# The sigmoid gate of a fused attention and MLP kernel: VectorE reads h from PSUM, and ScalarE's copy of h is removed

## The chip, the cores and the metric

The kernel runs on one core of a Trainium2 chip. The core has five engines with a queue each: TensorE (PE) for matrix products, VectorE (DVE), ScalarE (ACT), GpSimd (POOL) and SyncE (SP), which here only issues DMAs. SBUF is the working memory; PSUM holds the matrix products. The metric is the time of one execution on the device in microseconds (us), from which small differences cannot be told: runs of the kernel before lie between 1248.07 and 1251.84 us.

## What is computed

```python
# q, k, v: 4 batches x 8 heads x 576 tokens x 64
scores = (1/8) * q @ k.T
scores = where(scores >= 32nd largest of its row, scores, -1e9)
attn = softmax(scores) @ v              # -> x of 2304 tokens x 512
h = x @ w_in                            # w_in 512 x 2048
g = h * (1 / (1 + exp(-1.702 * h)))
x2 = g @ w_out                          # w_out 2048 x 512
h2 = ((x2 @ w1) * (x2 @ w2)) @ w3
out = h2 @ w_out2
```

The gate is computed as `(tanh(1.702/2 * h) + 1) * h`, with the factor 1/2 moved into the scale of x2.

## The kernel before

**Two phases.** The first phase does the attention and the first MLP in eight chunks of 288 tokens (half a batch). The second phase does the second MLP in blocks of 384 tokens. Only the first phase and its end are touched.

**Slots.** A chunk is walked in 18 slots, one attention tile (up to 128 query rows of 576 scores) for each. All engines have the same loop over the slots, and each does, in an order written out by hand, its own part of several tiles of different age. In slot s:

- PE transposes the probabilities of tile s-4, computes the scores of tile s+2, runs the slot's first MLP unit, weighs the values of tile s-4 (in about every second slot), and runs the slot's second unit.
- ACT evacuates the second unit of slot s-1, copies the transposed probabilities, copies the scores, takes the exponentials of tile s-2, makes `g_high` of the first unit of slot s-1, evacuates the first unit of slot s and makes `g_high` of the second unit of slot s-1.
- DVE searches the 32 largest scores of each row by four MAX8 and three MATCH_REPLACE8 over 576 columns, spread over two slots. Between them stand the gate of the first unit of slot s-1 (after the MAX8 of lines 914 and 928) and the gate of the second unit (after the MAX8 of lines 922 and 934), a small reciprocal and, for every second tile, `x_T_low` of tile s-5.
- POOL subtracts the penalty that masks the scores (L1114, `scores<-scores,penalty`), normalises the probabilities (L1139) and makes `g_low` (L1145).

**Units.** A chunk's MLP is 32 units of 12 matmuls each, for the chunk before the one whose attention is under way. Units 0 to 15 (called FF1 below) each make one 128x288 block of h in one of the two PSUM buffers `mp[0]`, `mp[1]` (`ff_ps` in the trace) in turn; units 16 to 31 (FF2) make the four blocks of x2, four units to a block, in the same two buffers. FF1 lies in slots 5 to 13 of a chunk, FF2 in slots 14 to 17 and 0 to 4 of the next. Slots 3, 7, 12 and 16 hold one unit, all others two.

**The gate of one block of h.** ACT writes `th = tanh(scale*h)` from PSUM (L793) and then `gf = 2**-25 * h` from PSUM (L796), which signals `h_copied`. DVE computes `gf = (th + 1) * gf` (L949) and signals `gate_done`. ACT rounds gf to fp16 as `g_high` (L805), POOL makes the rest as `g_low` (L1145). th and gf are rings of four blocks in SBUF. PE may write unit u of FF1 over unit u-2 once `h_copied` counts unit u-2 (line 642), and the first two blocks of x2 wait for the last two blocks of h in the same way.

**The scales.** V, w_in and w_out are scaled by powers of two found from their peaks, so that products fit fp16 (`make_scales`, lines 1003 to 1021); all use the one factor `TO_TOP`.

**The last chunk.** Its MLP units run after the attention is over. In slots 152 to 155 (FF1 slots of the last chunk) and later, ACT and DVE also split the second phase's weights into a high and a low part: at the end of ACT's slot `high_weights` (L827), at the end of DVE's slot `low_weights` (L1025), which waits for it. In slot 157 `high_x2` (L832) and `low_x2` (L1025) do so for the first block of x2.

Of the kernel before, what the change touches and what calls it, by code (L numbers as in the profile page):

```python
# [23 lines left out]
ALU = mybir.AluOpType  # L24
AXIS = mybir.AxisListType
ACT = mybir.ActivationFunctionType
# [5 lines left out]
CHUNK = S // 2  # L32
# [15 lines left out]
NU = 16  # L48
# [6 lines left out]
FF_RING = 4  # L55
# [29 lines left out]
PIECES = 8  # L85
PIECE = KD * FF1 // PIECES
TO_TOP = 2.0 ** -14
LEAST = 2.0 ** -100

GATE_SCALE = 2.0 ** -25  # L90
V_QUARTER = TOKENS * DM // P // 4


# [63 lines left out]
def wait(eng, sem, value):  # L157

    if not isinstance(value, int) or value > 0:
        eng.wait_ge(sem, value)  # L160
# [41 lines left out]
def block_of(u):  # L202

    return (u, True) if u < NU else (NU + (u - NU) // 4, (u - NU) % 4 == 3)


def build(nc, q_in, k_in, v_in, w_in_d, w_out_d, w1_d, w2_d, w3t_d, wo2_d, out_d, x2_d, w3o_d):
# [3 lines left out]
    def sb(name, shape, dtype, at=None):  # L211
        if at is None:
            at = place[0]
            place[0] += -(-int(np.prod(shape[1:])) * (2 if dtype is FP16 else 4) // 32) * 32
        pinned[name] = at
        return nc.alloc_sbuf_tensor_at(name, shape, dtype, offset=at)
# [16 lines left out]
    th = sb("tanh", [P, FF_RING, CHUNK], FP32)  # L233
    gf = sb("gate", [P, FF_RING, CHUNK], FP32)
# [12 lines left out]
    down = sb("down", [P, 3], FP32)  # L247
    scale = sb("scale", [P, 3], FP32)
    act_scales = sb("act_scales", [P, 2], FP32)
# [15 lines left out]
           for i, part in enumerate(("high", "low"))]  # L265
# [28 lines left out]
    mp = [nc.alloc_psum_tensor(f"ff_ps{i}", [P, 512], FP32) for i in range(2)]  # L294
    yp = [ps[:, 0, :], ps[:, 1, :], xq[0][:, :]]

    sem = nc.alloc_semaphore
# [17 lines left out]
    ff_done = sem("ff_done")  # L315
    passed_dve, passed_pool, passed_pe, passed_sp = (sem("passed_dve"), sem("passed_pool"), sem("passed_pe"),
                                                     sem("passed_sp"))
    h_copied, gate_done, g_high, g_low = sem("h_copied"), sem("gate_done"), sem("g_high"), sem("g_low")
    x2_copied, x2_stored = sem("x2_copied"), sem("x2_stored")
    stage_loaded = [sem("stage_loaded0"), sem("stage_loaded1")]  # L320
    w_high, w_low = sem("w_high"), sem("w_low")
# [30 lines left out]
    with nc.Block() as block:  # L352
# [180 lines left out]
        def _(pe):  # L533
# [85 lines left out]
            def three_products(out, stationary, moving, first, last_one):  # L619

                for n, (i, j) in enumerate(((0, 0), (0, 1), (1, 0))):
                    last = nc.tensor.matmul(out, stationary[i], moving[j], start=first and n == 0,  # L622
                                            stop=last_one and n == 2)
                return last

            def unit(c, u):
                blk, completes = block_of(u)
                if u == 0:

                    pe.wait_ge(xt_low, c.count(GROUPS, GROUPS))  # L630
                if c.reg is None and c.off == 0 and (u % 8 == 0 or u >= NU) and u < NU + 4:

                    for low in piece_low:
                        pe.wait_ge(low, u // 4 + 2 if u < NU else PIECES // 2 + u - NU + 1)

                if blk < 2:
                    if c.reg is None and c.off == 0:
                        pe.wait_ge(w3o_copied, WBLK - 1 + blk)
                    else:
                        pe.wait_ge(x2_copied, c.count(KD, blk - 1))  # L640
                elif blk < NU + 2:
                    pe.wait_ge(h_copied, c.count(NU, blk - 1))
                elif (u - NU) % 4 == 0:
                    pe.wait_ge(x2_copied, c.count(KD, blk - NU - 1))
                if u < NU:
                    for k in range(KD):
                        last = three_products(mp[blk % 2][:, 0:CHUNK], [w[:, k, u * P:(u + 1) * P] for w in w_in],
                                              [x[:, c.off % 2, k, :] for x in xt], k == 0, k == KD - 1)
                else:
                    m2, quarter = (u - NU) // 4, (u - NU) % 4  # L650
                    if m2 == 0:

                        pe.wait_ge(g_low, c.count(NU, 4 * quarter + 4))
                    for m in range(4 * quarter, 4 * quarter + 4):
                        last = three_products(mp[blk % 2][:, 0:CHUNK], [w[:, m, m2 * P:(m2 + 1) * P] for w in w_out],
                                              [g[:, m, :] for g in gt], m == 0, m == NU - 1)
                if completes:
                    last.then_inc(ff_done, 1)
# [63 lines left out]
        def _(act):  # L722
# [51 lines left out]
            def evacuate(c, u):  # L774

                blk, completes = block_of(u)
                if not completes:
                    return
                act.wait_ge(ff_done, c.count(BLOCKS, WBLK + blk + 1))
                src = mp[blk % 2][:, 0:CHUNK]  # L780
                if blk >= NU:
                    if blk == NU:

                        if c.reg is None and c.off == 0:
                            for stored in w3o_stored:
                                act.wait_ge(stored, 8 * WBLK)
                        act.wait_ge(x2_stored, c.count(16 * KD, 16))
                    act.activation(x2s[:, blk - NU, :], src, ACT.Copy, scale=act_scales[:, 1:2]
                                   ).then_inc(x2_copied, 1)
                else:  # L790

                    wait(act, gate_done, c.count(NU, blk + 1 - FF_RING))
                    act.activation(th[:, blk % FF_RING, :], src, ACT.Tanh, scale=act_scales[:, 0:1])  # L793

                    wait(act, g_low, c.count(NU, blk + 1 - FF_RING))
                    act.activation(gf[:, blk % FF_RING, :], src, ACT.Copy, scale=GATE_SCALE).then_inc(h_copied, 1)  # L796

            def high_gate(c, u):
                if u >= NU:
# [99 lines left out]
        def _(dve):  # L899
# [44 lines left out]
            def gate(c, u):  # L944

                if u >= NU:
                    return
                dve.wait_ge(h_copied, c.count(NU, u + 1))
                nc.vector.scalar_tensor_tensor(gf[:, u % FF_RING, :], th[:, u % FF_RING, :], 1.0, gf[:, u % FF_RING, :],  # L949
                                               ALU.add, ALU.mult).then_inc(gate_done, 1)  # L950

            def low_piece(i):
                dve.wait_ge(piece_high, i + 1)
# [27 lines left out]
            def chain(instruction):  # L981

                chained[0] += 1
                instruction.then_inc(peak_chain, 1)
                dve.wait_ge(peak_chain, chained[0])
# [17 lines left out]
            def make_scales(which, first, n):  # L1003

                dve.wait_ge(peak_read, first + n)
                values = peak[:, first:first + n]
                chain(nc.vector.tensor_scalar(values, values, LEAST, None, ALU.max))
                chain(nc.vector.tensor_scalar(values.bitcast(U32), values.bitcast(U32), 0x7F800000, None,
                                              ALU.bitwise_and))
                chain(nc.vector.tensor_scalar(down[:, first:first + n], values, TO_TOP, None, ALU.mult))  # L1010
                last = nc.vector.reciprocal(scale[:, first:first + n], down[:, first:first + n])
                if which == 0:
                    last.then_inc(v_scaled, 1)
                else:

                    chain(nc.vector.scalar_tensor_tensor(act_scales[:, 0:1], down[:, 0:1], 1.702 / 2, down[:, 1:2],
                                                         ALU.mult, ALU.mult))

                    chain(nc.vector.scalar_tensor_tensor(act_scales[:, 1:2], down[:, 0:1], 0.5 / GATE_SCALE,
                                                         down[:, 1:2], ALU.mult, ALU.mult))  # L1020
                    nc.vector.tensor_tensor(act_scales[:, 1:2], act_scales[:, 1:2], down[:, 2:3], ALU.mult
                                            ).then_inc(w_scaled, 1)
# [15 lines left out]
            def step(chunk):  # L1038
                for slot in slots(chunk):
# [4 lines left out]
                    for c, u in first_unit(old):  # L1044
                        gate(c, u)
# [10 lines left out]
                    for c, u in second_unit(old):  # L1056
                        gate(c, u)
                    if start == V_SCALE_SLOT:
                        read_peaks(0, 0, 1)
                        make_scales(0, 0, 1)  # L1060
                    search(new, 3)
                    if start == W_SCALE_SLOT:
                        make_scales(1, 1, 2)
# [130 lines left out]
```

## Time and profile before

| | us |
|---|---|
| median of three runs | 1249.68 (1248.07 to 1251.84) |
| the profiled execution | 1249.15 |
| its span, first to last instruction | 1246.9 |
| busy in the span: PE | 1090.3 (87%) |
| DVE | 939.3 (75%) |
| ACT | 668.4 (54%) |
| POOL | 488.6 (39%) |

The profile is of one execution. Its page gives busy times by engine, groups of instructions by line and tile, and in every group the idle time of the engine just before and what ended it. A windows view gives the busy time of each engine in a stretch, with the granted clock of PE (1.00 is 2.4 GHz, 0.50 is 1.2 GHz). A timeline lists single instructions by start and duration. The durations of neighbours on DVE and ACT overlap a little: an instruction's start is shown before the end of the one ahead of it. A wait is put down to the engine whose signal came last.

### The profile page before, as it was taken

To read this page: it belongs to the slowest core of one execution; us is meant where nothing else is said; L and a number is where in the kernel's file an instruction comes from. 1 tells how busy PE (TensorE), PEld (TensorE's weight loads), DVE (VectorE), ACT (ScalarE), POOL (GpSimd) and SP (SyncE) were. 2 spreads that over 40 slices of the span, in tenths; PEclk is the share of its full clock that TensorE was granted. 3 is DMA by queue.
4 is the path that set the end of the run, shared out by engine and by line. 5 is a ranking of instruction groups with operands and counts; after the bars stand their busy time and mean duration, and the time that the engine had idled before them with its cause. 6 is when DMAs were issued, how large, how long until landed. Compare 5 with 4: busy or idle time off the path is not lost.

```text
span 1246.9 us, 25714 instructions
## 1 busy us (share of the span) xinstructions
PE 1090.3 (87%) x8710; PEld 803.0 (64%) x8710; DVE 939.3 (75%) x1954; ACT 668.4 (54%) x1374; POOL 488.6 (39%) x714
## 2 busy tenths in 40 slices
PE   2599867798888989889879889978989999999998
PEld 0344344565665566556556556655769999999997
DVE  4999999999999999999999999999241321311302
ACT  2355577667766766766676776676562222222211
POOL 0333466655655655665565565566320000000000
PEclk9999999898999899899899999999999999999999
DMA  9933152321012031000202101000331001011000
GB/s 285 373 116 117 67 134 68 91 65 31 1 30 68 3 81 54 2 25 12 65 21 69 49 2 30 12 2 6 131 122 35 23 28 50 9 41 50 0 25 25
DMA packets 29866, 75.43 MB, mean 60 GB/s; under 512 B 2481, under 2 KB 14257, under 8 KB 27825
## 3 DMA queue, kind: packets, MB, share of 16 engines
q1 hardware_dynamic: 29744, 73.93, 19.1%
q8 instruction: 61, 1.00, 0.3%
q14 instruction: 61, 0.49, 0.1%
HBM read 62.39 MB, written 11.53 MB: 59 GB/s over the span
## 4 chain that ended last, share of the span: by engine, by line
DVE 39%; PE 28%; issue 27%; DVEq 2%; ACT 1%; DMA 1%; POOL 0%; SPq 0%; POOLq 0%; ACTq 0%
PE ff_ps L622 20%; DVE search L925 8%; PE scores_ps L622 5%; DVE search L919 5%; DVE top L922 5%; DVE search L931 5%; DVE top L914 4%; DVE gate L949 3%; PE x_T_ps L622 3%; DVE peaks L966 2%; DVEq L160 2%; DVE top L934 1%; DVE top L928 1%; DVE inverse_total L942 1%; DMA v_first_quarter<-v_rows_in 1%
## 5 line engine op out<-in xcount | busy, mean ns | idle before, releaser
L1114 POOL TENSOR_TENSOR scores<-scores,penalty 128x576 f32<-128x576 f32 x144 | 204.6, 1421 | 116.3 <-ACT penalty L743 116.2
L567 PE MATMUL probs_T_ps<-identity,scores 128*128 128x128 f32 x720 | 113.6, 291 | 117.6 <-POOL scores L1139 115.1
L1090 DVE TENSOR_TENSOR ab_T<-a_sb,ff_ps 128x384 f32<-128x384 f32 x48 | 26.6, 555 | 211.1 <-PE ff_ps L622 211.1
L567 PEld LDWEIGHTS probs_T_ps<-identity,scores 128*128 128x128 f32 x720 | 82.8, 146 | 157.4 <-POOL scores L1139 151.4
L743 ACT ACTIVATE penalty<-scores,edges 128x576 f32<-128x576 f32 x144 | 110.9, 770 | 127.2 <-POOL edges L1122 127.0
L1139 POOL TENSOR_SCALAR scores<-scores,inverse_total 128x576 f32<-128x576 f32 x144 | 121.1, 841 | 100.6 <-DVE inverse_total L942 100.6
L622 PE MATMUL ff_ps<-x_T_high,w_in_high 128*128 128x288 f16 x512 | 154.9, 303 | 2.9 <-ACT gate L796 2.9
L622 PE MATMUL ff_ps<-x_T_low,w_in_high 128*128 128x288 f16 x512 | 154.0, 301 | 0.0
L622 PE MATMUL ff_ps<-x_T_high,w_in_low 128*128 128x288 f16 x512 | 153.1, 299 | 0.0
L622 PE MATMUL ff_ps<-g_high,w_out_high 128*128 128x288 f16 x512 | 147.9, 289 | 1.0 <-POOL g_low L1145 1.0
L622 PE MATMUL ff_ps<-g_low,w_out_high 128*128 128x288 f16 x512 | 146.9, 287 | 0.0
L622 PE MATMUL ff_ps<-g_high,w_out_low 128*128 128x288 f16 x512 | 146.9, 287 | 0.0
L1145 POOL TENSOR_TENSOR g_low<-gate,g_high 128x288 f16<-128x288 f32 x128 | 103.5, 809 | 87.4 <-ACT g_high L805 87.4
L553 PE MATMUL scores_ps<-keys,queries 64*64 64x288 f32 (+1 forms) x1280 | 114.7, 466 | 21.4 <-DMA keys<-k_T 11.6
L752 ACT ACTIVATE scores<-scores,edges 128x576 f32<-128x576 f32 x144 | 112.5, 781 | 34.1 <-POOL scores L1114 34.0
L622 PE MATMUL ff_ps<-x_high,w_high 128*128 128x384 f32 x384 | 128.4, 334 | 0.9 <-issue 0.9
L622 PE MATMUL ff_ps<-x_high,w_low 128*128 128x384 f32 x384 | 128.3, 334 | 0.0
L622 PE MATMUL ff_ps<-x_low,w_high 128*128 128x384 f32 x384 | 128.3, 334 | 0.0
L591 PE MATMUL x_T_ps<-probs_T,v_rows 128*64 128x128 f32 (+1 forms) x1920 | 108.8, 264 | 9.2 <-ACT probs_T L761 7.7
L591 PEld LDWEIGHTS x_T_ps<-probs_T,v_rows 128*64 128x64 f32 x1920 | 92.0, 142 | 35.5 <-issue 35.5
L914 DVE MAX8 top<-scores 128x8 f32<-128x576 f32 x144 | 107.5, 747 | 2.1 <-issue 2.1
L922 DVE MAX8 top<-search 128x8 f32<-128x576 f32 x144 | 107.0, 743 | 0.0
(87 smaller groups left out, 2312.6 us busy)
## 6 DMA issues: line engine op xcount, KB each, us to landing
queries<-q_T SPq DMA_DIRECT2D x32, 288.0 KB, 4.3
keys<-k_T SPq DMA_DIRECT2D x16, 576.0 KB, 8.1
x_scratch<-x_out SPq DMA_DIRECT2D x32, 144.0 KB, 1.7
x_T<-x_scratch SPq DMA_DIRECT2D x6, 768.0 KB, 4.7
out<-y_out SPq DMA_DIRECT2D x18, 256.0 KB, 2.0
v_rows<-v_rows_in SPq DMA_DIRECT2D x8, 512.0 KB, 3.6
w_T<-w_T_in SPq DMA_DIRECT2D x1, 4096.0 KB, 40.4
whole_weight<-w_in SPq DMA_DIRECT2D x2, 2048.0 KB, 15.2
```

Source lines behind the costliest of these rows:

```text
L553: last = nc.tensor.matmul(ps[col:col + queries.stop - queries.start, half, 0:HALF], qx[rows, t.g, i, queries], kx[rows, t.g, i, half * HAL ...
L567: last = nc.tensor.transpose(ptp[:, j * P:(j + 1) * P], row[:, min(j * P, S - P):min((j + 1) * P, S)], ident[:, :])
L591: last = nc.tensor.matmul(out[odd * D:(odd + 1) * D, cols], vn[:, j, first:first + D], pt[:, tile.ring(2), j * P + queries.start:j * P + q ...
L622: last = nc.tensor.matmul(out, stationary[i], moving[j], start=first and n == 0, stop=last_one and n == 2)
L743: act.activation(pen[:, :], sc[:, t.ring(RING), :], ACT.Relu, bias=thr[:, r:r + 1], scale=-PENALTY).then_inc(pen_done, 1)
L752: act.activation(row, row, ACT.Exp, bias=negm[:, r:r + 1], scale=SCALE, accum_out=total[:, r:r + 1]).then_inc(exp_done, 1)
L914: nc.vector.max(tops[:, 0:8], row).then_inc(search_a, 1)
L922: nc.vector.max(tops[:, 8:16], rest).then_inc(search_a, 1)
L925: nc.vector.match_replace(rest, tops[:, 8:16], rest, FLOOR).then_inc(search_a, 1)
L1114: pool.tensor_tensor(row, row, pen[:, :], ALU.subtract).then_inc(masked_done, 1)
L1139: pool.tensor_scalar(row, row, rinv[:, r:r + 1], 1.0, ALU.mult, ALU.mult).then_inc(norm_done, 1)
L1145: pool.tensor_tensor(gt[1][:, u, :], gf[:, u % FF_RING, :], gt[0][:, u, :], ALU.subtract).then_inc(g_low, 1)
```

## The change

VectorE's gate takes h from PSUM instead of from ScalarE's copy in SBUF. The copy goes. ScalarE's tanh now signals VectorE (`tanh_done`), PE waits for `gate_done` instead of `h_copied` before it writes a buffer again, and the wait for `g_low` of the block four units earlier, which kept ScalarE from overwriting gf, moves to VectorE. The factor 2^-25 that the copy applied to h is taken up by the scales: V is scaled by 2^-3 and w_in by 1.0 in place of 2^-14 for both, so `make_scales` sets each scale by an instruction of its own.

```diff
 TO_TOP = 2.0 ** -14
+V_TO_TOP, W_IN_TO_TOP = 2.0 ** -3, 1.0
 LEAST = 2.0 ** -100
-GATE_SCALE = 2.0 ** -25
@@ PE, unit
                 elif blk < NU + 2:
-                    pe.wait_ge(h_copied, c.count(NU, blk - 1))
+                    pe.wait_ge(gate_done, c.count(NU, blk - 1))
@@ ACT, evacuate
                     wait(act, gate_done, c.count(NU, blk + 1 - FF_RING))
-                    act.activation(th[:, blk % FF_RING, :], src, ACT.Tanh, scale=act_scales[:, 0:1])
-                    wait(act, g_low, c.count(NU, blk + 1 - FF_RING))
-                    act.activation(gf[:, blk % FF_RING, :], src, ACT.Copy, scale=GATE_SCALE).then_inc(h_copied, 1)
+                    act.activation(th[:, blk % FF_RING, :], src, ACT.Tanh, scale=act_scales[:, 0:1]
+                                   ).then_inc(tanh_done, 1)
@@ DVE, gate
-                dve.wait_ge(h_copied, c.count(NU, u + 1))
-                nc.vector.scalar_tensor_tensor(gf[:, u % FF_RING, :], th[:, u % FF_RING, :], 1.0, gf[:, u % FF_RING, :],
-                                               ALU.add, ALU.mult).then_inc(gate_done, 1)
+                dve.wait_ge(tanh_done, c.count(NU, u + 1))
+                wait(dve, g_low, c.count(NU, u + 1 - FF_RING))
+                nc.vector.scalar_tensor_tensor(gf[:, u % FF_RING, :], th[:, u % FF_RING, :], 1.0,
+                                               mp[u % 2][:, 0:CHUNK], ALU.add, ALU.mult).then_inc(gate_done, 1)
@@ DVE, make_scales
-                chain(nc.vector.tensor_scalar(down[:, first:first + n], values, TO_TOP, None, ALU.mult))
+                for i, to_top in enumerate((V_TO_TOP, W_IN_TO_TOP, TO_TOP)[first:first + n]):
+                    chain(nc.vector.tensor_scalar(down[:, first + i:first + i + 1], values[:, i:i + 1], to_top, None,
+                                                  ALU.mult))
@@
-                    chain(nc.vector.scalar_tensor_tensor(act_scales[:, 1:2], down[:, 0:1], 0.5 / GATE_SCALE,
+                    chain(nc.vector.scalar_tensor_tensor(act_scales[:, 1:2], down[:, 0:1], 0.5,
```

## Rows read from the trace of the kernel before

**Rows 1.** Windows: length, busy PE, PEld, DVE, ACT, POOL, clock, DMA share, GB/s.

```profile
464.00:566.50 102.50, 91.00 (x877) 61.88 (x875) 102.50 (x226) 70.48 (x153) 58.93 (x89) 0.95 0.09 25
...
880.00:890.00 10.00, 10.00 (x103) 8.16 (x100) 0.70 (x3) 3.48 (x7) 1.79 (x4) 1.00 0.05 16
```

**Rows 2.** One wait of DVE from 170 to 880 us: total, times, longest.

```profile
DVE x_T_low L962 <- ACT x_T_high L772: 1.5, 1, 1.5
```

**Rows 3.** Windows of line 949 (the gate) alone: length, busy DVE, clock, DMA.

```profile
170.00:880.00 710.00, 88.58 (x112) 0.95 0.14 39
880.00:1247.00 367.00, 6.86 (x16) 1.00 0.13 46
```

**Rows 4.** Timeline, two gates of the fifth chunk: start us, duration us, instruction.

```profile
603.13 0.30 PE L622 MATMUL ff_ps<-x_T_high,w_in_high 128*128 128x288 f16 x1
...
603.78 1.41 POOL L1114 TENSOR_TENSOR scores<-scores,penalty 128x576 f32<-128x576 f32 x1 [1.13 <-ACT penalty L743]
...
604.28 1.22 DVE L949 SCALAR_TENSOR_TENSOR gate<-tanh,gate 128x288 f32<-128x288 f32 x1
...
606.68 0.73 POOL L1145 TENSOR_TENSOR g_low<-gate,g_high 128x288 f16<-128x288 f32 x1 [0.59 <-ACT g_high L805]
...
606.95 0.33 DVE L962 SCALAR_TENSOR_TENSOR x_T_low<-x_T_ps,scale,x_T_high 128x128 f16<-128x128 f32 x1
...
608.52 0.43 DVE L949 SCALAR_TENSOR_TENSOR gate<-tanh,gate 128x288 f32<-128x288 f32 x1
```

**Rows 5.** Groups by form, DVE and ACT: count, busy us, mean ns, idle before.

```profile
L1090 DVE TENSOR_TENSOR ab_T<-a_sb,ff_ps 128x384 f32<-128x384 f32 x48 | 26.6, 555 | 211.1 <-PE ff_ps L622 211.1
...
L962 DVE SCALAR_TENSOR_TENSOR x_T_low<-x_T_ps,scale,x_T_high 128x128 f16<-128x128 f32 x64 | 21.0, 328 | 9.4 <-ACT x_T_high L772 9.4
...
L962 DVE SCALAR_TENSOR_TENSOR x_T_low<-x_T_ps,scale,x_T_high 128x64 f16<-128x64 f32 x16 | 4.2, 261 | 0.0
...
L1010 DVE TENSOR_SCALAR down<-peak 128x2 f32<-128x2 f32 x1 | 0.2, 171 | 0.0
...
L796 ACT ACTIVATE gate<-ff_ps 128x288 f32<-128x288 f32 x128 | 52.6, 411 | 0.0
```

**Rows 6.** Timeline of a slot with two FF1 units in the fourth chunk.

```profile
423.78 0.30 PE L622 MATMUL ff_ps<-x_T_high,w_in_high 128*128 128x288 f16 x1
...
425.26 0.29 PE L622 MATMUL ff_ps<-x_T_high,w_in_high 128*128 128x288 f16 x1
...
428.85 0.77 PE L567 MATMUL probs_T_ps<-identity,scores 128*128 128x128 f32 x5 [1.95 <-POOL scores L1139]
...
429.18 0.43 DVE L949 SCALAR_TENSOR_TENSOR gate<-tanh,gate 128x288 f32<-128x288 f32 x1
```

**Rows 7.** Timeline of the last chunk's FF1, slots 153 and 154.

```profile
906.11 1.05 ACT L827 ACTIVATE w3o_high<-w_stage 128x1024 fp32r<-128x1024 f32 x1
...
907.20 1.23 DVE L1025 TENSOR_TENSOR w3o_low<-w_stage,w3o_high 128x1024 fp32r<-128x1024 f32 x1 [2.11 <-ACT w3o_high L827]
...
908.34 0.82 DVE L949 SCALAR_TENSOR_TENSOR gate<-tanh,gate 128x288 f32<-128x288 f32 x2
...
909.18 0.48 ACT L793 ACTIVATE tanh<-ff_ps,act_scales 128x288 f32<-128x288 f32 x1
909.56 0.40 ACT L796 ACTIVATE gate<-ff_ps 128x288 f32<-128x288 f32 x1
909.85 0.44 ACT L805 ACTIVATE g_high<-gate 128x288 f16<-128x288 f32 x1
910.18 1.05 ACT L827 ACTIVATE w3o_high<-w_stage 128x1024 fp32r<-128x1024 f32 x1
```

**Rows 8.** Timeline of the last chunk, slots 157 and 158, to its fourth FF2 unit.

```profile
919.65 1.48 ACT L832 ACTIVATE x_high<-x_T 128x1536 fp32r<-128x1536 f32 x1
...
921.16 1.76 DVE L1025 TENSOR_TENSOR x_low<-x_T,x_high 128x1536 fp32r<-128x1536 f32 x1 [2.57 <-ACT x_high L832]
...
925.41 0.28 PE L622 MATMUL ff_ps<-g_high,w_out_high 128*128 128x288 f16 x1 [1.01 <-POOL g_low L1145]
```

More of the change, by code:

```diff
@@ L317, in build @@
                                                      sem("passed_sp"))
-    h_copied, gate_done, g_high, g_low = sem("h_copied"), sem("gate_done"), sem("g_high"), sem("g_low")
+    tanh_done, gate_done, g_high, g_low = sem("tanh_done"), sem("gate_done"), sem("g_high"), sem("g_low")
     x2_copied, x2_stored = sem("x2_copied"), sem("x2_stored")
```

## The prediction

> **What bounds the kernel now.** I read the profile in four steps, from the whole to the single instruction.
>
> First the windows view, to see which engine sets which stretch. In the fourth to fifth chunk DVE is busy for 102.50 of 102.50 us while PE is busy for 91.00, and at 880 to 890 us it is the other way round: PE 10.00 of 10, DVE 0.70 [rows 1]. From about 30 us to 877 us the kernel is as long as DVE's work, a chunk taking 102.4 us; from there to the end it is as long as PE's. The mean clock of 0.95 in the chunk says that PE spent a tenth of it at 1.2 GHz, so its 91 us hold some 5 us of slow matmuls. PE has 11.5 us of idle time in a chunk. DVE waits for almost nothing: 1.5 us for ACT in 710 [rows 2].
>
> Second the busy time of the gate alone: 88.58 us for 112 gates before 880 us, 791 ns each, and 6.86 us for the last 16, 429 ns each [rows 3]. The same instruction costs 0.36 us more under the attention than after it.
>
> Third the timeline, to see why. The gate at 604.28 us takes 1.22 us, the one at 608.52 takes 0.43 [rows 4]. What differs is POOL: its penalty subtraction runs from 603.78 to 605.19, and the gate ends at 605.50, 0.31 us after it, which is 288 columns at some 1.05 ns, the slope of step 1. The gate stands still until POOL's instruction is over. In each slot the first gate stands where POOL does L1114; the second stands where POOL is free. The neighbour `x_T_low` at 606.95 is the counter-example: same operation, one input from PSUM, and it takes its usual 0.33 us (mean 328 ns, [rows 5]) in the middle of POOL's `g_low` at 606.68 to 607.41 [rows 4]. So it is a gate with both tensors in SBUF that waits for POOL.
>
> The rule behind that reading is in the Trainium skill, "SBUF — State Buffer", section "Who interferes with whom": a VectorE instruction with two SBUF inputs contends with a GpSimd instruction that reads SBUF, one with a single SBUF input does not. The trace agrees (1.22 against 0.33 us).
>
> **The change part by part.** All sums are made against the profiled execution, 1249.15 us (span 1246.9 and 2.25 around it); the median is 0.5 us more.
>
> *1. The gate, 112 times on DVE's full stretch.* After the change one input is in PSUM. Its price is not in the trace, but neighbours are. The same operation with a PSUM input takes 328 ns for 128 columns and 261 ns for 64 [rows 5]: 67 ns for 64 columns, so 160 more columns cost 168 ns and 288 columns 496 ns. A plain tensor_tensor with one PSUM input takes 555 ns for 384 columns [rows 5]; 96 fewer at the same slope make 455 ns. I take 495, since it is the same operation, and keep 455 as the lower end; the upper end is the gate as it is now, 791, if POOL still blocks it. 112 x 495 ns is 55.4 us, so 88.6 - 55.4 = 33.1 us go (37.6 with 455 ns). DVE has no idle time in this stretch, so all of it is on the path as long as DVE stays the bound.
>
> A rule of the skill speaks against the move: "Perfetto Trace Analysis", section "Optimizing Scalar/DVE Operations", puts the access overhead of VectorE at about 60 ns on SBUF and 125 ns on PSUM, and that of ScalarE lower on PSUM. As an estimate from that page the gate would cost 65 ns more, 430 to 495 ns, and 112 gates 7.3 us more. The row of the second gate and the slope above give the same 65 ns; it is the wait for POOL that outweighs them here.
>
> *2. ScalarE's copy.* 128 copies of 411 ns, 52.6 us of ACT [rows 5]. ACT is busy 70.48 of 102.50 us in a chunk [rows 1], so I count nothing while DVE is the bound; only in the last chunk does it stand in a chain (step 5).
>
> *3. PE's new wait.* Now a buffer is free when ACT has copied it; after the change when DVE's gate is done, and that is later, since the gates have fixed places in DVE's slot. Two sizes. The first unit of a slot: in the fifth chunk it starts at 603.13, the gate of two units before starts at 604.28 [rows 4] and would end at 604.78, so PE waits 1.65 us. The second unit: at 425.26 PE goes straight on from the first (start 423.78, 1.48 us a unit), and the gate it will have to wait for is the one at 429.18 [rows 6], so it slips by some 4 us, of which 1.95 us are idle time that PE has now anyway before the next transposes at 428.85 [rows 6]. A chunk has 9 slots with FF1 units; the pairs that bite are the first units of slots 6, 9 and 14 by up to 1.7 us, and the second units of slots 6, 9, 10 and 11, which then start when DVE is at the end of its slot. Behind a late unit wait PE's transposes and scores; who needs those? The scores are made two slots ahead of DVE's search, so a slip of 2 us is covered. ACT's evacuation of the second unit comes first in its slot and would hold up the copies behind it by about 1 us; the first thing DVE would feel is `x_T_low`, which now waits 1.5 us once [rows 2] and has about 3 us of slack by the order of the slots. Added up, I find 9 us of forced idle time of PE per chunk, against 11.5 us idle now, less the 4.7 us by which a chunk gets shorter (33.1 / 7), and more by some 3 us, since the modelled end of a unit (0.16 us beyond the 1.48) counts as busy before each of about 20 gaps: 9 us against 9.8. It just fits, and no longer where PE runs at 1.2 GHz. I count 4 us over all chunks, ends 0 and 21 (3 us in each of seven).
>
> *4. DVE's new wait for `g_low`.* It asks for the block four units earlier. In [rows 4] POOL makes `g_low` within about 4 us of a gate, and four units are two slots, some 12 us. Nothing; and queued behind it would be all of DVE's searches. The scales: one more instruction of about 0.17 us (the group of L1010 in [rows 5]), 0.2 us.
>
> *5. The last chunk.* Here the attention is over, DVE has idle time and the chain through the gate counts. Take T = 0 at the start of a weight split on ACT (906.11). DVE's half starts at +1.09, the gates at +2.23 [rows 7]. The first gate ends at +2.73, and only then may PE start the unit that the next tanh needs; its 12 matmuls take 11 x 0.123 + 0.29 = 1.64 us, so that tanh comes at about +4.5 in place of +3.07 (909.18). After it 0.29 us are saved, the copy's place between 909.56 and 909.85. The next split is then 5.2 us after the first, not 4.07 (910.18): 1.1 us for each of three such steps, 3.3 us. After the fourth split (914.25) comes the split of x2: tanh at +5.95, x_high (1.48 us) to +7.8, x_low, 1.68 us up to the gate's start, at +9.5, gate to +10.0, and then PE's first FF2 unit, which did not wait for this before. Three units on, PE is at +14.5; before, the fourth FF2 unit started at 925.41 [rows 8], +11.16. Another 3.3 us. Together 6.7 us, on PE's path, since PE is the bound from 877 us on. Ends 4 and 9.
>
> Sum: 1249.15 - 33.1 + 4.0 + 0.2 + 6.7 = 1227 us.
>
> **The rivals.**
>
> *PE sets the pace of part of a chunk.* The mechanism of step 3 at its upper end: PE's forced idle time does not fit, and 3 us of each chunk's gain go. 1249.15 - 33.1 + 21 + 6.9 = 1244. For it: step 3 fits by less than 1 us. Against: between the biting slots there are light ones (7, 12) that take a lag up.
>
> *PE becomes the bound, slower than before.* By step 3 PE's chunk is 91.0 - 3.2 us of work and 9 us of forced idle time, 96.8, against DVE's new 97.7. From there each us of PE at 1.2 GHz instead of 2.4 adds half a us to each chunk. If the new waits, which cut PE's work up, raise the time at 1.2 GHz from 10 to 25 us of a chunk (mean clock 0.88), PE needs 96.8 + 7.5 = 104.3 us, 6.6 more than DVE, and the kernel 1249.15 - 33.1 + 6.9 + 7 x 6.6 = 1269 us. It ends slower than before from 20 us of a chunk at 1.2 GHz. Against: in [rows 6] PE has an idle gap of 1.95 us in one piece now, and the new waits move such gaps rather than lengthen them.
>
> *The gate's excess isn't due to its operands.* Then each gate costs 65 ns more by the rows of step 1, 7.3 us, and the last chunk 6.7: 1263 us. Against: the two rows of DVE under POOL's instructions.
>
> *More than forecast.* Gate at 455 ns, no slip, the last chunk at 4: 1249.15 - 37.6 + 4.2 = 1216.
>
> **How the numbers follow.** Forecast 0.66, its own range 1219 to 1235 (step 1 and 5 at their ends, step 3 up to 10). PE in part 0.13. PE the bound 0.08. Excess stays 0.03. More than forecast 0.10. 1216 to 1246 holds the forecast, the upside and PE in part, 0.89 less what lies outside at both ends, about 0.82. A measurement tells 0.3% (3.7 us) from no change. Faster by more: forecast, upside and most of PE in part, 0.87. Slower by more: the two last but one, 0.10 with what PE in part may add. The rest, 0.03, within 0.3%.
>
> **What the profile would show.** Step 1: L949 at 450 to 500 ns with a maximum near its minimum, gates at the same length under L1114; a chunk of DVE at 97.7 us, still without idle time. Step 3: PE waits for DVE's gate at L622, in all some 60 us, and its wait for POOL at the transposes shrinks by a similar sum; the clock of a chunk stays near 0.95. If PE takes over, DVE's chunk shows idle time before `x_T_low` or before a gate. Step 5: the weight splits of the last chunk 5.2 us apart. What would make the forecast wrong: a clock of 0.90 in the chunks, or long gates under POOL.

## The result and the profile after

The changed kernel takes 1220.8 us (median, 1220.37 to 1221.08), the kernel before 1250.8 in the same comparison: a ratio of 0.976 with a 95% interval of 0.974 to 0.978. The forecast was 1227, in a range of 1216 to 1246. The profiled execution has a span of 1218.3 us; that of before had 1246.9, so 28.6 us are to be found.

The page's first part, the gate by windows (length, busy DVE, clock, DMA), a chunk by windows (columns as in [rows 1]) and the group of the gate:

```profile
PE 1070.4 (88%) x8710; PEld 799.1 (66%) x8710; DVE 898.6 (74%) x1955; ACT 645.7 (53%) x1246; POOL 469.8 (39%) x714
```

```profile
170.00:850.00 680.00, 48.56 (x112) 0.98 0.15 41
```

```profile
451.80:547.90 96.10, 86.02 (x877) 60.13 (x874) 96.10 (x226) 67.91 (x137) 57.04 (x88) 1.00 0.09 26
```

```profile
L949 DVE SCALAR_TENSOR_TENSOR gate<-tanh,ff_ps 128x288 f32<-128x288 f32 x128 | 55.3, 436 | 10.3 <-ACT tanh L793 10.3
```

The 112 gates of the stretch in which DVE is the bound take 48.56 us, not 88.58 [rows 3]: 40.0 us less. The chunk that [rows 1] shows (the fourth to fifth) takes 96.1 us, not 102.5 [rows 1], and DVE is still busy for all of it. The clock of that chunk is 1.00 where it was 0.95. The gate's minimum, median and maximum are in the view of its line:

```profile
L949 DVE SCALAR_TENSOR_TENSOR gate<-tanh,ff_ps x128: 424/433/455, 175.2 to 892.3; 128x288 f32<-128x288 f32 x128
```

Its two lengths have become one. The timeline shows it under POOL's penalty subtraction, as in [rows 4], where it took 1.22 us:

```profile
386.40 1.40 POOL L1116 TENSOR_TENSOR scores<-scores,penalty 128x576 f32<-128x576 f32 x1 [0.59 <-ACT penalty L743]
...
387.21 0.42 DVE L949 SCALAR_TENSOR_TENSOR gate<-tanh,ff_ps 128x288 f32<-128x288 f32 x1
```

Sorted by what POOL does when the gate starts: before, 61 of the 128 gates started under the penalty subtraction and took 1.08 us in the mean, and 60 started with POOL idle and took 0.44; after, 55 start under the subtraction, at a mean of 0.434 us, and 29 with POOL idle, at 0.442. The rest start under other instructions of POOL.

The waits (total, times, longest) show where PE's idle time went:

```profile
PEld ff_ps L622 <- DVE gate L949: 73.9, 71, 3.0
PE probs_T_ps L567 <- POOL scores L1141: 60.4, 40, 11.3
PE ff_ps L622 <- DVE gate L949: 50.8, 44, 3.4
```

PE waits 50.8 us for gates (PEld is the weight load, whose own waits for the gates are listed apart), 40.4 of them before the end of the attention and the rest after it. Its wait for POOL before the transposes is 60.4 us; in the kernel before it was

```profile
PE probs_T_ps L567 <- POOL scores L1139: 115.1, 74, 11.3
```

so the new wait stands largely in the place of the old one.

Two places lose. In the second chunk DVE waits 5.8 us where it waited 1.5 [rows 2], which eats all that the faster gates save there: from the last `x_T_low` of the first chunk to that of the second it is 118.3 us, and 118.4 before.

```profile
DVE x_T_low L962 <- ACT x_T_high L772: 5.8, 1, 5.8
```

And the last part is longer. The last `x_T_low` marks the end of the attention; the timelines of before and of after show it at

```profile
889.71 0.35 DVE L962 SCALAR_TENSOR_TENSOR x_T_low<-x_T_ps,scale,x_T_high 128x128 f16<-128x128 f32 x1 [7.88 <-ACT x_T_high L772]
```

```profile
853.47 0.35 DVE L962 SCALAR_TENSOR_TENSOR x_T_low<-x_T_ps,scale,x_T_high 128x128 f16<-128x128 f32 x1 [7.88 <-ACT x_T_high L772]
```

36.2 us earlier; from it to the end of the span it is 364.9 us, not 357.2, so 7.7 us are given back. The account: -40.0 for the gates, +4.3 for the wait in the second chunk, -0.5 unexplained, +7.7 after the attention: -28.5 of the measured -28.6.

### The profile page after: what moved, and what is told of

Its sections match the earlier page's. It is cut to its first block, busy times and chain, and to the rows that moved or that the text cites. A ratio compares the mean times of both kernels' runs of the same rounds, so it can differ in the third digit from the quotient of the medians.

```text
span 1218.3 us, 25711 instructions
## 1 busy us (share of the span) xinstructions
PE 1070.4 (88%) x8710; PEld 799.1 (66%) x8710; DVE 898.6 (74%) x1955; ACT 645.7 (53%) x1246; POOL 469.8 (39%) x714
## 4 chain that ended last, share of the span: by engine, by line
DVE 35%; PE 30%; issue 26%; DVEq 2%; DMA 2%; ACT 1%; POOL 1%; SPq 0%; ACTq 0%; POOLq 0%
PE ff_ps L622 21%; DVE search L923 8%; PE scores_ps L622 5%; DVE search L929 5%; DVE top L920 5%; DVE search L917 4%; DVE top L912 3%; PE x_T_ps L622 3%; DVE gate L949 2%; DVE peaks L966 2%; DVEq L160 2%; DVE top L932 1%; DVE top L926 1%; DVE inverse_total L940 1%; DMA v_first_quarter<-v_rows_in 1%
## 5 line engine op out<-in xcount | busy, mean ns | idle before, releaser
L622 PE MATMUL ff_ps<-x_T_high,w_in_high 128*128 128x288 f16 x512 | 151.9, 297 | 46.6 <-DVE gate L949 46.6
L743 ACT ACTIVATE penalty<-scores,edges 128x576 f32<-128x576 f32 x144 | 111.3, 773 | 131.9 <-POOL edges L1124 127.9
L567 PE MATMUL probs_T_ps<-identity,scores 128*128 128x128 f32 x720 | 109.3, 284 | 62.8 <-POOL scores L1141 60.4
L1141 POOL TENSOR_SCALAR scores<-scores,inverse_total 128x576 f32<-128x576 f32 x144 | 116.0, 806 | 100.1 <-DVE inverse_total L940 100.1
L622 PE MATMUL ff_ps<-x_T_low,w_in_high 128*128 128x288 f16 x512 | 151.3, 295 | 0.0
L1147 POOL TENSOR_TENSOR g_low<-gate,g_high 128x288 f16<-128x288 f32 x128 | 96.4, 754 | 109.8 <-ACT g_high L803 104.6
L553 PE MATMUL scores_ps<-keys,queries 64*64 64x288 f32 (+1 forms) x1280 | 108.7, 446 | 21.5 <-DMA keys<-k_T 11.7
L622 PEld LDWEIGHTS ff_ps<-x_T_high,w_in_high 128*128 128x128 f16 x512 | 51.1, 100 | 96.9 <-DVE gate L949 67.9
```

The lines of the kernel that those rows point to most:

```text
L553: last = nc.tensor.matmul(ps[col:col + queries.stop - queries.start, half, 0:HALF], qx[rows, t.g, i, queries], kx[rows, t.g, i, half * HAL ...
L567: last = nc.tensor.transpose(ptp[:, j * P:(j + 1) * P], row[:, min(j * P, S - P):min((j + 1) * P, S)], ident[:, :])
L743: act.activation(pen[:, :], sc[:, t.ring(RING), :], ACT.Relu, bias=thr[:, r:r + 1], scale=-PENALTY).then_inc(pen_done, 1)
L1141: pool.tensor_scalar(row, row, rinv[:, r:r + 1], 1.0, ALU.mult, ALU.mult).then_inc(norm_done, 1)
L1147: pool.tensor_tensor(gt[1][:, u, :], gf[:, u % FF_RING, :], gt[0][:, u, :], ALU.subtract).then_inc(g_low, 1)
```

## The experiments

In each comparison the kernel before ran on the same chip (1249.4 to 1250.1 us). "After the attention" below is the time from the last `x_T_low` to the end of the span, in the profiled execution.

**PE's new wait alone.** On the kernel before:

```diff
-                    pe.wait_ge(h_copied, c.count(NU, blk - 1))
+                    pe.wait_ge(gate_done, c.count(NU, blk - 1))
```

> The kernel before with PE's new wait alone: PE waits for the gate instead of ScalarE's copy, while the copy stays and the gate still reads it from SBUF. If PE's wait costs only where PE is the bound (the last chunk) and is covered in the chunks, the chunks stay at 102.4 us and the time rises by the 7 to 8 us of the last chunk, to about 1258 us. If the wait also makes PE late for VectorE, chunks become longer than 102.4 us and the time is 1265 us or more. The gates keep their two lengths (0.43 and about 1.04 us).

Measured: 1255.4 us, ratio 1.005 (1.003 to 1.007). Its runs spread more than those of the others, from 1252.6 to 1263.8. The part after the attention is 369.6 us, 12.4 more than before, where the changed kernel lost 7.7. ScalarE's copy, which is still in the chain, explains about 1 us of the difference (the next run has it too and takes 366.0). The rest goes with PE's clock: in the first 50 us after the attention it falls to 1.2 GHz three times here (at 900.3, 917.3 and 927.6 us), once in the next run, and the three steps in which it does so are 1.2, 1.4 and 1.7 us longer than the same steps there at 2.4 GHz. The attention ends 5.1 us earlier, at 884.56. Two chunks took 99.4 us in place of 102.1 and 102.4, the others 0.4 to 0.9 us more than before, and DVE waits longer than before in none of them but the second (2.6 us, before 1.5). So PE's wait does not starve DVE. The chunks move with the gates: PE's later units shift ACT and POOL, 47 gates stand under the penalty subtraction and not 61, and the gate's mean is 700 ns. In the two short chunks the 16 gates take 10.1 and 10.2 us in place of 12.8 and 13.2, which is the whole difference:

```profile
L949 DVE SCALAR_TENSOR_TENSOR gate<-tanh,gate 128x288 f32<-128x288 f32 x128 | 89.1, 700 | 12.4 <-ACT gate L796 12.4
```

My two expectations both missed the sum (1258 and 1265): one took the last part too small, neither saw the shift of the gates. The rival "PE becomes late for VectorE" has fallen but for some 1 us in the second chunk.

**ScalarE's copy kept.** On the changed kernel, ACT copies h into the gate's ring as before, DVE overwrites it:

```diff
-                    act.activation(th[:, blk % FF_RING, :], src, ACT.Tanh, scale=act_scales[:, 0:1]
-                                   ).then_inc(tanh_done, 1)
+                    act.activation(th[:, blk % FF_RING, :], src, ACT.Tanh, scale=act_scales[:, 0:1])
+                    wait(act, g_low, c.count(NU, blk + 1 - FF_RING))
+                    act.activation(gf[:, blk % FF_RING, :], src, ACT.Copy, scale=2.0 ** -25).then_inc(tanh_done, 1)
```

> The changed kernel with ScalarE's copy of h left in (its output in the gate's ring is overwritten by VectorE, and VectorE waits for the copy as before): only the place of the gate's input and PE's wait differ from the kernel before. If the gain is all the gate's operand, the chunks stay at 96.1 us and only the last chunk feels the copy, 0.3 us in each of three steps: 1221 to 1223 us. If ScalarE's freed 52 us are part of the gain, the chunks lengthen and the time is 1230 us or more.

Measured: 1221.4 us, ratio 0.977 (0.975 to 0.979), chunks of 96.1 us, gates of 435 ns, 366.0 us after the attention (1.1 more than the changed kernel). The 52 us of ScalarE are worth nothing in the chunks and about 1 us at the end. At the full clock the weight splits at the end stand 5.44 us apart with the copy and 5.14 without, the 0.3 us a step that was expected. Since this kernel has both the copy and PE's wait, what separates it from the run above is the gate's input (with the scales that go with it and the moved wait for `g_low`, in which DVE never stands): 1255.4 against 1221.4 us.

**The gate at another moment, both inputs in SBUF.** On the kernel before:

```diff
                     search(old, 4)
-                    for c, u in first_unit(old):
-                        gate(c, u)
                     search(new, 1)
                     search(old, 5)
+                    for c, u in first_unit(old):
+                        gate(c, u)
```

> The kernel before with one move: VectorE's first gate of a slot stands two searches (about 1.4 us) later, after GpSimd's penalty subtraction is over. Both inputs stay in SBUF, the copy and PE's old wait stay. If the gate is slow because it has two SBUF inputs while GpSimd works, the first gates fall from 1.04 us to 0.45 to 0.6 us and the time to about 1215 us (66 gates, 0.5 us each), with no cost in the last chunk. If it is the instruction's form and not the moment, the first gates stay near 1.04 us and the time at 1250 us.

Measured: 1222.3 us, ratio 0.977 (0.976 to 0.979). The mean gate falls to 534 ns, with the operands and the instruction as they were:

```profile
L949 DVE SCALAR_TENSOR_TENSOR gate<-tanh,gate 128x288 f32<-128x288 f32 x128 | 67.9, 534 | 9.5 <-ACT gate L796 9.5
```

So it is the moment together with the two SBUF inputs. It did not reach 1215: DVE waits 3.5 us for a load in the second chunk, not 1.5, and the gates now meet other POOL instructions. 28 start under `g_low` (mean 0.62 us) and 36 under the normalisation (0.60 us). One of them:

```profile
417.48 0.74 POOL L1145 TENSOR_TENSOR g_low<-gate,g_high 128x288 f16<-128x288 f32 x1
417.96 0.57 DVE L949 SCALAR_TENSOR_TENSOR gate<-tanh,gate 128x288 f32<-128x288 f32 x1
```

It ends at 418.53, 0.31 us after POOL's instruction (418.22), just as the long gate in [rows 4] did. In 18 of the 36 cases under the normalisation it is the other way round: the gate is shown only 0.05 us behind POOL's start and keeps its length, and POOL's instruction is the longer one, 1.02 to 1.10 us where it mostly takes 0.75:

```profile
425.98 1.10 POOL L1139 TENSOR_SCALAR scores<-scores,inverse_total 128x576 f32<-128x576 f32 x1
426.03 0.43 DVE L949 SCALAR_TENSOR_TENSOR gate<-tanh,gate 128x288 f32<-128x288 f32 x1
```

The chunks take 97.8 to 98.2 us, and the part after the attention 357.6, as before: a different way to most of the same gain, without the price at the end.

One rival is left by these runs. The slow gate does not only read two tensors in SBUF, it also writes over one of them. The changed kernel has an instruction with two inputs in SBUF that writes elsewhere, the one that makes the low part of w_out. With POOL idle it takes 1.26 us. Under the penalty subtraction, in

```profile
238.04 1.41 POOL L1116 TENSOR_TENSOR scores<-scores,penalty 128x576 f32<-128x576 f32 x1 [0.60 <-ACT penalty L743]
...
238.31 2.22 DVE L954 SCALAR_TENSOR_TENSOR w_out_low<-piece,scale,w_out_high 128x1024 f16<-128x1024 f32 x1
```

it ends at 240.53, 1.08 us after POOL's, for 1024 columns at the gate's 1.05 ns each. So writing in place is not needed.

**VectorE's half of the splits one slot later.** On the changed kernel:

```diff
-                    if start == X2_SPLIT_SLOT:
+                    if start == X2_SPLIT_SLOT + 1:
                         low_x2(0)
-                    if start in FF2_SPLIT_SLOTS:
-                        low_weights(FF2_SPLIT_SLOTS[start])
+                    if start is not None and start - 1 in FF2_SPLIT_SLOTS:
+                        low_weights(FF2_SPLIT_SLOTS[start - 1])
```

> The changed kernel, but VectorE's half of each weight split, and of the x2 split, stands one slot later, so that no gate stands behind it. If the last chunk's 7.6 us come from the chain tanh, split on ScalarE, split on VectorE, gate, PE, they go: about 1213 to 1214 us, with the splits on ScalarE about 4 us apart. If they come from the longer release of a buffer by itself (tanh, then gate), the time stays within 2 us of 1221.

Measured: 1208.1 us, ratio 0.966 (0.964 to 0.967), 12.7 less than the changed kernel and more than either expectation. After the attention it is 353.5 us: the 7.7 us are gone, and 3.7 with them. The timeline (two views of one stretch, DVE then ACT) shows the chain cut:

```profile
869.12 0.45 DVE L949 SCALAR_TENSOR_TENSOR gate<-tanh,ff_ps 128x288 f32<-128x288 f32 x1 [0.77 <-ACT tanh L793]
869.49 1.22 DVE L1027 TENSOR_TENSOR w3o_low<-w_stage,w3o_high 128x1024 fp32r<-128x1024 f32 x1
```

```profile
870.82 1.05 ACT L825 ACTIVATE w3o_high<-w_stage 128x1024 fp32r<-128x1024 f32 x1
...
873.76 1.05 ACT L825 ACTIVATE w3o_high<-w_stage 128x1024 fp32r<-128x1024 f32 x1
```

A gate stands before its slot's split and waits for its tanh alone. The four ACT splits are 2.5, 3.4 and 2.9 us apart, in the mean two units of PE (2 x 1.48), and PE is busy for 25.70 of the 27 us from 866 to 893, so PE sets the pace again. Of the 12.7 us 11.4 lie after the attention; the others lie in the second chunk, where the load landed sooner in this execution.

**The same on the kernel before.**

> The kernel before with the same later place of VectorE's half of the splits. The changed kernel gained 12.7 us by it, more than the 7.7 us that the last chunk had lost. If the excess of 5 us is the old cost of the splits, which the kernel before has too, this one gains 3 to 5 us, to about 1246 us. If the later place repairs the new chain alone, it stays at 1250 us.

Measured: 1248.8 us, ratio 0.999 (0.998 to 1.000); after the attention 355.0 us in place of 357.2. Of the 11.4 us that the place of the splits gave the changed kernel after the attention, 2.2 were an old cost that both kernels had; the other 9.2 belong to the change: its 7.7 us and 1.5 more. These lie at the split of x2, which starts on ACT 5.3 us after the fourth weight split here and 4.2 in the changed kernel with the later splits, and at the split behind it (3.05 against 2.74); ACT has the copies to do here and not there, but no run shows that it is they. The whole time gained 1.3 us, and the expectation of 3 to 5 was too high.

**Two loads ahead of V.** In SyncE's queue of the third chunk (`fixed == 2`, while PE is at the second chunk's values), on the changed kernel:

```diff
                     load_piece(12)
+                    load_piece(13)
+                    load_piece(14)
                     load_v(chunk, 0)
-                    for i in range(13, 2 * PIECES):
+                    for i in range(15, 2 * PIECES):
```

> The changed kernel with two loads of SyncE's queue in the second chunk reordered: pieces 13 and 14 of w_out are loaded ahead of V, whose issue waits for PE's values of the chunk before. If the 5.8 us that VectorE waits before x_T_low at 231 us come from a load queued behind V's wait, most of it goes: about 1216 us (1221 less 4 to 5). If they come from PE's lag under its new wait, the time stays at 1221 us.

The reason for the run is in the trace of the changed kernel. The wait of DVE at 231 us is for ACT, and ACT at that time waits for a DMA; SyncE issued it at 223.59 us, right behind V, whose issue waits for PE (waits of ACT from 222 to 233 us, waits of SyncE from 190 to 260 us, timeline of SyncE):

```profile
ACT w_out_high L813 <- DMA piece<-w_out: 8.0, 1, 8.0
```

```profile
SPq L381 <- PE x_T_ps L591: 15.9, 1, 15.9
```

```profile
206.03 0.37 SPq L428 DMA_DIRECT2D piece<-w_out  x1
222.27 0.37 SPq L381 DMA_DIRECT2D v_rows<-v_rows_in  x1
222.68 0.87 SPq L384 DMA_DIRECT2D v_rows<-v_rows_in  x1
223.59 0.59 SPq L428 DMA_DIRECT2D piece<-w_out  x1
```

Measured: 1214.7 us, ratio 0.972 (0.970 to 0.974), 6.2 us less than the changed kernel. The wait of 5.8 us is gone, and the second chunk takes 111.3 us in place of 118.3.

**The same on the kernel before.**

> The kernel before with pieces 13 and 14 of w_out loaded ahead of V. On the changed kernel the same reorder gained 6.2 us. If the load queued behind V hurts only since VectorE is faster, this one gains no more than the 1.5 us that VectorE waits there now: about 1248.5 us. If it held the kernel back as much before, 1244 us.

Measured: 1248.7 us, ratio 0.999 (0.998 to 1.000), that is 0.7 us. The load behind V was nearly free before and costs some 6 us after: the faster VectorE ran into it.

**The gate's scalar from a column.** On the changed kernel, with `unit_col` a column of ones in SBUF:

```diff
-                nc.vector.scalar_tensor_tensor(gf[:, u % FF_RING, :], th[:, u % FF_RING, :], 1.0,
+                nc.vector.scalar_tensor_tensor(gf[:, u % FF_RING, :], th[:, u % FF_RING, :], unit_col[:, 0:1],
                                                mp[u % 2][:, 0:CHUNK], ALU.add, ALU.mult).then_inc(gate_done, 1)
```

> The changed kernel with one operand of the gate in another form: the scalar 1.0 is read from a column of 128 values in SBUF instead of standing in the instruction. It asks why the gate takes 436 ns where 495 was forecast from x_T_low, which has such a column. If the column costs the 60 ns, the gate takes 490 to 500 ns, 112 of them 6.7 us more: about 1227.5 us. If the fp16 input and output of x_T_low cost them, the gate stays at 436 ns and the time at 1221 us. It doesn't contend with GpSimd in either case.

Measured: 1225.2 us, ratio 0.981 (0.979 to 0.983), chunks of 97.1 us, and

```profile
L950 DVE SCALAR_TENSOR_TENSOR gate<-tanh,unit_col,ff_ps 128x288 f32<-128x288 f32 x128 | 62.8, 494 | 9.9 <-ACT tanh L794 9.9
```

494 ns, within 1 ns of the forecast's 495. The column costs 58 ns; 53 of these gates start under the penalty subtraction, at a mean of 0.492 us, so it doesn't contend either. The time rose by 4.4 us, not 6.7: the chunks are each 1.0 us longer, as they should be, but the wait in the second chunk was 4.0 us in this execution, not 5.8, and the part after the attention 0.9 us shorter.

**Both remedies.** The later splits and the earlier pieces on the changed kernel:

> Both remedies on the changed kernel: the weight splits' VectorE half one slot later, and pieces 13 and 14 ahead of V. The run with the first alone took 1208.1 us. If the second is worth 4 to 5 us by itself and the two lie in different chunks, they add: about 1204 us. If the wait in the second chunk is PE's lag, 1208 us.

Measured: 1202.3 us (1202.1 to 1202.8), ratio 0.962 (0.961 to 0.964). The two add: 12.7 + 6.2 = 18.9 expected from the single runs, 18.5 measured. It beats both kernels.

## Why the prediction was right, point by point

**The bound and the cause.** That DVE sets the first 877 us, and that the first gate of a slot waits out POOL's instruction because both its inputs are in SBUF, held. The run with the gate moved shows the timing, the run with the copy kept shows the operand; each removes the long gates under the penalty subtraction without the other. The rival "the excess isn't due to its operands" has fallen.

**Step 1, mis-sized.** I took 495 ns for the new gate from `x_T_low`; it takes 436, and the term is 40.0 us, not 33.1. The two rows between which I chose were 455 (no scalar column) and 495 (with one), and I took the second as "the same operation". It was the same operation with one operand more: `x_T_low` reads its scalar from a column, and that is the 58 ns. The estimate from the Trainium skill, "Perfetto Trace Analysis", section "Optimizing Scalar/DVE Operations", 65 ns more for PSUM, seemed to confirm the 495. The measurement decides, and it shows no such surcharge here: the gate with one input in PSUM takes 433 ns (median of 128), the one from SBUF with POOL idle 435 to 439.

**Step 2** held: 52 us of ScalarE taken away, nothing gained in the chunks.

**Step 3, right in size by luck.** The forecast was 4 us, from PE's slip spread over the chunks; measured are 4.3, in one place and mostly from another cause: a queue that I had not followed, SyncE's, where a weight piece stands behind V, which waits for PE's values. I had looked for what waits behind PE's wait on PE and on ACT, not for who issues a load on PE's signal. DVE stands idle from 225.65 us on in place of 230.26, 4.6 us sooner. V was issued 1.2 us sooner (222.27 us, before 223.51), but the piece behind it was there only 0.3 us sooner (ACT's split of it starts at 229.64, before 229.97), and the difference is the 4.3. PE's new wait alone made DVE's wait 1.2 us longer, and faster gates without it (the run with the gate moved) 2.0. In the later chunks PE's wait costs DVE nothing: up to the end of the attention PE waits 40.4 us for gates, 5.8 a chunk where I had 9 us of forced idle time, and its wait for POOL shrinks by 54.7.

**The clock** did not do what I feared. In the chunks it rose from 0.95 to 1.00 (in the second it fell, from 0.93 to 0.90). In the kernel before PE's longest idle gap in a chunk is 3.4 us, and the clock falls at its end and once more right behind the next, of 2.0 us (timeline and window of the kernel before):

```profile
505.70 0.69 PE L567 MATMUL probs_T_ps<-identity,scores 128*128 128x128 f32 x2 [3.42 <-POOL scores L1139]
```

```profile
505.00:511.00 6.00, 5.30 (x25) 2.83 (x25) 6.00 (x14) 3.55 (x7) 3.97 (x6) 0.50 0.00 0
```

In the changed kernel the longest gap in the chunk of 1.00 is 1.85 us, with 10.1 us idle in all against 11.5. So the rival "PE becomes the bound" had the sign wrong. That the new waits did it by cutting the long gaps is likely and not shown: the kernel with the moved gate, without these waits, has 0.98 and a longest gap of 2.5 us.

**Step 4** held: no wait of DVE for POOL's `g_low` appears.

**Step 5** held in its chain and nearly in size: 7.7 us, forecast 6.7. From the fourth weight split on, 3.2 us were lost where I had 3.3; the rest of the loss lies ahead of it, 4.4 us for 3.3. I had put the weight splits 5.2 us apart (4.07 before, [rows 7]); they start at

```profile
871.10 1.04 ACT L825 ACTIVATE w3o_high<-w_stage 128x1024 fp32r<-128x1024 f32 x1
...
877.32 1.04 ACT L825 ACTIVATE w3o_high<-w_stage 128x1024 fp32r<-128x1024 f32 x1
...
882.46 1.04 ACT L825 ACTIVATE w3o_high<-w_stage 128x1024 fp32r<-128x1024 f32 x1
```

so 5.14 us apart once and 6.22 once (the first pair, 865.96 to 871.10, is 5.14 too). The odd one is PE at the lower clock after it waited 2.0 us for a gate (timeline of PE, then windows of 2 us with the columns of [rows 1]):

```profile
873.83 0.30 PE L622 MATMUL ff_ps<-x_T_high,w_in_high 128*128 128x288 f16 x1 [2.02 <-DVE gate L949]
...
874.42 0.44 PE L622 MATMUL ff_ps<-x_T_low,w_in_high 128*128 128x288 f16 x1
874.66 0.44 PE L622 MATMUL ff_ps<-x_T_high,w_in_low 128*128 128x288 f16 x1
```

```profile
874.00:876.00 2.00, 2.00 (x11) 1.30 (x10) 0.13 (x1) 0.24 (x1) 0.73 (x1) 0.55 0.00 0
876.00:878.00 2.00, 2.00 (x12) 1.27 (x11) 0.00 (x0) 1.41 (x3) 0.50 (x1) 0.59 0.00 0
```

The matmuls are 0.24 us apart, not 0.12, and the split behind them is 1.1 us late. That is the missing us: in the profiled execution of the run with two loads ahead of V the clock stays at 1.00 there, the splits are 5.15, 5.13 and 5.14 us apart, and the part after the attention takes 363.7 us, 1.2 less and 6.4 more than the kernel before, close to the forecast's 6.7.

**The sum.** 1249.15 - 40.0 + 4.3 + 7.7 = 1221.2, and 1220.6 was the profiled execution. Between the forecast's 1227 and this stand 6.9 us less for the gate, 0.3 and 1.0 us more for the second chunk and the end, and 0.2 for the scales, which I did not find again.

What stays open: 0.5 us of the account, what raised the clock in the chunks, and why the later splits gave the changed kernel 1.5 us more after the attention than its 7.7 and the old 2.2 together.

## What to carry to other kernels

Where an engine that is busy all the time shows two lengths for one instruction, lay its timeline beside GpSimd's before anything else; a second input in SBUF, or the moment, may be what to change. Take a price from a neighbour only after comparing every operand, a scalar column included. And when an engine off the bound gets a later release, follow each signal it gives to the end, the DMA queue too: the two losses here (12 us) sat in the order of queues, and another order in both won 18.5 us more.

## What the runs showed of the hardware

- A scalar_tensor_tensor on VectorE of 128x288 fp32 takes 433 ns (median) with one input in PSUM and 435 to 439 ns with both in SBUF and GpSimd idle. A scalar read from a column in SBUF adds 58 ns (494 against 436).
- With both inputs in SBUF and GpSimd's instruction already running, it ends 0.30 to 0.32 us after that instruction, whether that is a tensor_tensor (L1114: 61 of 61; L1145) or a tensor_scalar (L1139). Where the two start within some 0.05 us of each other it can be GpSimd's that is longer (1.10 us for 0.75, 18 times with the moved gate). With one input in PSUM, 55 of 55 under the penalty subtraction stayed at 0.42 to 0.45 us.
- The same holds without writing in place: 1024 columns with both inputs in SBUF took 2.22 us and ended 1.08 us after GpSimd's instruction, against 1.26 us alone.
- GpSimd had waited for the gates in turn: before, 41 of the 128 `g_low` started while a gate was unfinished and took 0.95 us in the mean, against a median of 0.73; after, none does, and the mean fell from 809 to 754 ns.
- PE's granted clock in a chunk was 0.95 before and 1.00 after, with nearly the same busy share (0.89 and 0.90): before, it fell to 0.50 at the end of an idle gap of 3.4 us and right behind one of 2.0; after, no gap of that chunk was over 1.85 us and it did not fall.
